# Padding between the SBUF buffers of a retention and feed-forward kernel

## What was changed

Six tensors that nothing reads or writes are declared between the others. A row `[P, n]` of float32 takes 4n bytes in each partition: 384, 128, 384, 64, 128 and 288 bytes. Everything behind such a gap moves up by that much. No instruction is added or taken away.

```diff
+        sb("gap0", [P, 96])
         w_hi_a = sb("w_hi_a", [P, EARLY * SLOT], F32R)
+        sb("gap1", [P, 32])
         w_lo_a = sb("w_lo_a", [P, EARLY * SLOT], F32R)
+        sb("gap2", [P, 96])
         x_hi = sb("x_hi", [P, KC, TOKENS], F32R)
         x_lo = sb("x_lo", [P, KC, TOKENS], F32R)
         stage = sb("stage", [P, 2, SLOT])
         lin = sb("lin", [P, 2, TB])
         g32 = sb("g32", [P, 2, TB])
+        sb("gap3", [P, 16])
         g_hi = sb("g_hi", [P, 2, TB], F32R)
         g_lo = sb("g_lo", [P, 2, TB], F32R)
         one = sb("one", [P, 1])
         three = sb("three", [P, 1])
+        sb("gap4", [P, 32])
         psum = ctx.enter_context(nc.psum_tensor("psum", [P, 8, BANK], F32))
...
         w_hi_b = sb("w_hi_b", [P, EARLY * SLOT], F32R)
+        sb("gap5", [P, 72])
         w_lo_b = sb("w_lo_b", [P, EARLY * SLOT], F32R)
```

## What the kernel has to compute

```python
for t in range(S):
    state = gamma[None, :, None, None] * state + np.einsum('bhd,bhe->bhde', k[:, :, t], v[:, :, t])
    y[:, :, t] = scale * np.einsum('bhd,bhde->bhe', q[:, :, t], state)
...
# layer 1: w_in 512 x 2048, w_out 2048 x 512
h = x @ w_in
g = np.maximum(h, 0.0) + np.log1p(np.exp(-np.abs(h)))
x = g @ w_out
...
# layer 2: the same sizes
h = x @ w_in
g = h * np.clip(h + 3.0, 0.0, 6.0) / 6.0
out = g @ w_out
```

## The kernel as it stood

| what | value |
|---|---|
| time, median of 3 | 600.44 us (599.83 to 600.54) |
| the profiled execution's own span | 599.4 us |
| PE (TensorE matmul) busy | 589.3 us, 98%, 2768 matmuls |
| PEld (weight load) busy | 483.0 us, 81% |
| DVE (VectorE) busy | 261.6 us, 44% |
| ACT (ScalarE) busy | 192.9 us, 32% |
| POOL (GpSimd) busy | 25.0 us, 4% |
| mean granted TensorE clock | 0.999 of full speed |
| chain that ended last | PE 92%, DMA 2%, ACT 2%, DVE 1% |

### One profiled run, no edit

How to read it: one execution, slowest core, us unless ns; L and a number is a source line. 1 busy time by engine, 2 the same in 40 slices (tenths; PEclk the granted TensorE clock), 3 DMA queues, 4 the chain that set the end, 5 groups by cost and what they waited for, 6 DMA issues and landing times.

```text
span 599.4 us, 7845 instructions
## 1 busy us (share of the span) xinstructions
PE 589.3 (98%) x2768; PEld 483.0 (81%) x2768; DVE 261.6 (44%) x444; ACT 192.9 (32%) x283; POOL 25.0 (4%) x24
## 2 busy tenths in 40 slices
PE   7989999999999999999999999999999999999997
PEld 6979788888788888788888888888888888888886
DVE  4788665443433323455545632332433232433321
ACT  4444555533533332555554311100301110310112
POOL 2535000000000000000000000000000000000000
PEclk9999999999999999999999999999999999999999
DMA  8965233320000000022332000000100000100001
GB/s 297 316 219 185 78 118 105 106 71 0 0 0 0 0 0 0 0 99 76 105 105 76 30 0 0 0 0 0 70 0 0 0 0 0 70 0 0 0 0 70
DMA packets 11961, 32.89 MB, mean 55 GB/s; under 512 B 1456, under 2 KB 1456, under 8 KB 11952
## 3 DMA queue, kind: packets, MB, share of 16 engines
q1 hardware_dynamic: 11952, 32.78, 15.8%
HBM read 29.63 MB, written 3.15 MB: 55 GB/s over the span
## 4 chain that ended last, share of the span: by engine, by line
PE 92%; DMA 2%; ACT 2%; DVE 1%; SPq 1%; issue 1%; POOL 0%; ACTq 0%; DVEq 0%; POOLq 0%
PE psum L566 29%; PE psum L568 29%; PE psum L567 29%; PE psum L510 2%; DMA table<-table_in 1%; DMA stage<-weights_in 1%; PE psum L552 1%; PE psum L534 1%; PE psum L544 1%; SPq L253 1%; DVE state L446 1%; ACT lin L375 0%; ACT q_diag L344 0%; DVE g L468 0%; ACT lin L373 0%
## 5 line engine op out<-in xcount | busy, mean ns | idle before, releaser
L379 ACT ACTIVATE lin<-psum,three 128x512 f32<-128x512 f32 x48 | 33.1, 689 | 221.2 <-PE psum L568 221.0
L468 DVE SCALAR_TENSOR_TENSOR g<-psum,lin 128x512 f32<-128x512 f32 x48 | 33.1, 690 | 132.3 <-ACT lin L375 132.3
L472 DVE SCALAR_TENSOR_TENSOR g<-lin,psum 128x512 f32<-128x512 f32 x48 | 33.0, 687 | 114.9 <-ACT lin L379 114.9
L566 PE MATMUL psum<-x_hi,w_hi_a 128*128 x192 | 75.2, 392 | 1.1 <-issue 0.7
L566 PE MATMUL psum<-x_hi,w_hi_b 128*128 x192 | 75.9, 396 | 0.0
L566 PE MATMUL psum<-g_hi,w_hi_b 128*128 128x512 f32 x192 | 75.9, 396 | 0.0
L567 PE MATMUL psum<-g_lo,w_hi_b 128*128 128x512 f32 x192 | 75.9, 396 | 0.0
L567 PE MATMUL psum<-x_lo,w_hi_b 128*128 x192 | 75.9, 396 | 0.0
L568 PE MATMUL psum<-g_hi,w_lo_b 128*128 128x512 f32 x192 | 75.9, 395 | 0.0
L568 PE MATMUL psum<-x_hi,w_lo_b 128*128 x192 | 75.9, 395 | 0.0
L568 PE MATMUL psum<-g_hi,w_lo_a 128*128 128x512 f32 x192 | 74.8, 390 | 0.0
(11 more groups left out here) (47 smaller groups left out, 703.1 us busy)
## 6 DMA issues: line engine op xcount, KB each, us to landing
stage<-weights_in SPq DMA_DIRECT2D x32, 512.0 KB, 3.3
qk<-qk_in SPq DMA_DIRECT2D x24, 256.0 KB, 5.2
kv<-kv_in SPq DMA_DIRECT2D x10, 512.0 KB, 5.9
out_t<-stage SPq DMA_DIRECT2D x12, 256.0 KB, 2.2
table<-table_in SPq DMA_DIRECT2D x1, 512.0 KB, 6.9
kv<-kv_in SPq DMA_DIRECT2D x2, 256.0 KB, 3.8
table<-table_in SPq DMA_DIRECT2D x1, 256.0 KB, 7.2
table<-table_in SPq DMA_DIRECT2D x1, 6.0 KB, 3.5
```

The costliest lines, as they stand in the source:

```text
L379: act.activation(lin[:, buf, :], hidden[buf], ACT.Relu, bias=three[:, 0:1]).then_inc(lin_ready, 1)
L468: dve.scalar_tensor_tensor(out=g32[:, buf, :], in0=hidden[buf], scalar=0.0, in1=lin[:, buf, :], op0=ALU.max, op1=ALU.add).then_inc(hidden_ ...
L472: dve.scalar_tensor_tensor(out=g32[:, buf, :], in0=lin[:, buf, :], scalar=6.0, in1=hidden[buf], op0=ALU.min, op1=ALU.mult).then_inc(hidden ...
L566: pe.matmul(to, w[0], x[0], start=start, stop=False)
```

## On the chip

About level: a run takes 0.42% more time than it did.

The padding makes the kernel slower by a little: 602.66 us (601.37 to 603.21, 6 runs) against 600.49 us (599.83 to 600.56, 6 runs), a ratio of 1.0042 with a 95% interval of 1.0031 to 1.0052.

A forecast was written before the change was run, and what follows sets the result against it. TensorE was taken to bound the kernel from the feed-forward stage on. From 600.4 us, the b half saves 7.1 us, and a possible further gain of 14.3 us would reach 579 us; forecast 592 us, range 570 to 608.

The forecast's parts named there:

- TensorE bounds the kernel after retention: From the feed-forward stage on: three matmul lines hold 87% of the chain of waits, with nothing between them.
- the 6.2 ns: Feed-forward matmuls: b half 233.1 ns against 226.9 in the a half, put down to 64 bytes of address phase.
- The price of 7.1 us: Feed-forward, b half: its 1,152 matmuls losing 6.2 ns each would save 7.1 us.
- The step that failed: Feed-forward: moving phases removes the present relation of both halves, so the b half loses its 6.2 ns, worth 7.1 us.
- a guess that no run bears out: Feed-forward: all 2,304 matmuls another 6.2 ns below 226.9 would save 14.3 us more, 579 us.
- The rival named in the prediction: Feed-forward: any offset from phase 0 costs, a half also 233.1 ns, 607.6 us; slower had chance 0.30.

The follow-up runs named there:

- the first map: Whole computation left out: TensorE alone runs 3,072 float32r matmuls, sets of 12 at each of 16 x 16 phase pairs; 226.7 ns at equal phases, 232.8 ns at 64 bytes.

## Looking back

### Why the prediction was wrong

The forecast was 592 us, a gain of 1.4%; the padding made the kernel 0.4% slower, 602.66 us against 600.49 us. In this section a tensor's phase is its start address in the partition modulo 512 bytes (modulo 256 where that is said), the spacing is the distance between the starts of two matmuls in a row, the a and b halves are the matmuls with weights from w_hi_a and w_lo_a or from w_hi_b and w_lo_b, and x and g are the moving operands (x_hi, x_lo and g_hi, g_lo). The three passes of a group are hi x hi, hi x lo and lo x hi; the third alone reads the low weights (w_lo_a or w_lo_b).

**The main cause.** The float32r matmuls of 512 columns averaged 226.7 ns only where weights and moving operand had the same address modulo 256 bytes in every matmul of the sequence. Before, that held in the a half; the padding ended it, and gave it to the b half in a part of its matmuls alone. The a half went from 227 to 232 ns, 5.2 us more over its 1,152 matmuls, and the b half only from 233.3 to 231.4 ns, 2.2 us less. Net 3.0 us in the feed-forward layers, 2.2 us in the measured times.

**What was right.** TensorE bounds the kernel after retention with nothing between its matmuls; the time is their number times their spacing; the 6.2 ns by which the spacing of the b half is longer come from 64 bytes of address phase, and not from the other engines. A kernel of matmuls alone, with every other engine idle, showed 226.7 ns at equal phases and 233 ns at 64 bytes. The price of 7.1 us for the b half's 6.2 ns was about right too: one gap of 448 bytes that brings its weights to the phase of everything else, in place of the six, gave 592.18 us, with 600.28 us for the kernel before run beside it, a ratio of 0.987, and turned 233.3 into 226.7 ns: 8.1 us less. That this is the forecast's 592 us doesn't make the forecast right: it is the time of another layout.

**The step that failed** is "It removes the present relation of both halves. The b half (1,152 matmuls) losing its 6.2 ns is worth 7.1 us". It took any other relation between weights and moving operand for as good as equality. The term of 7.1 us measured 2.2 us, and the a half, which the sum took to lose nothing, lost 5.2 us. The phases that the six gaps give are 0 and 128 for the a weights, 256 and 32 for the b weights, 0 and 64 for the two moving operands: not one of the four pairings (a or b weights with x or g) is equal modulo 256 in all its passes. These relations could have been worked out from the diff before the run; the prediction didn't do it for the kernel after. Alone, the b part of the change, which puts w_hi_b at equal phase modulo 256 but w_lo_b 32 bytes off, left the kernel at 599.6 us, ratio 0.9994. The same six gaps, resized so that all phases are equal modulo 256, gave 591.97 us, ratio 0.9865.

**Behind it stood a guess that no run bears out**, that the a half may gain another 6.2 ns below 226.9 ns once its phases are no longer equal. A table of 16 by 16 phases, measured with matmuls alone, has no mean below 226.6 ns: equality is the best of all, 192 bytes ahead comes next at 228.9 ns, the rest lie at 232 to 235 ns. So a spacing that depends on where weights and moving operand lie to each other is shown for float32r; that the weight load is what takes the time is not. In bf16 512 columns took the same 215.9 ns at 0, 32 and 64 bytes.

**The rival named in the prediction was nearer the truth**: phase 0 is good, any offset costs, the a half rises to 233.1 ns and the b half stays there, 607.6 us. Its direction and its account of the a half hold in the main (231.9 ns measured), with one correction: what counts is equality, not phase 0, since moving everything by 384 bytes gave 600.17 us, ratio 1.0001. It was too high by 4.9 us, most of it (1.5 ns on 2,304 matmuls, 3.5 us) because it charged 233.1 ns for every matmul, while the mixed phases average 231.6 ns.

**Why the losses are so broad.** Two effects that no price for each pair of operands gives. First, an odd pass among the three slows a neighbour too: with w_lo_a alone moved by 128 bytes off the other operands of the a half, the three passes on x took 227.7, 232.3 and 233.8 ns, though only the third had unequal phases. The a half averaged 231.3 ns and the kernel took 605.17 us, where a price for the odd third would have given 602.9. In the b part alone the odd pass was even the shortest, 228.4 ns, and the one ahead of it took 238.7. Second, after a step of 64 bytes back to equal phases it takes ten matmuls to return to 226.7 ns, and the kernel changes between its moving operands x and g every twelve: with g alone moved by 64 bytes, x, whose phases were still equal, rose to 230.1 and 230.8 ns, and the gain of equal phases was gone, 600.47 us.

**What stays open.** The runs show a rhythm that locks, not what stalls. Matmuls alone with narrower weights, or taking turns between two phases, didn't tell what waits for what, and at 448 columns 64 bytes apart are better than equal (202.2 against 206.7 ns). The measured loss of 2.2 us is a little under the 3.0 us of the feed-forward layers; the profiled times of retention vary by up to 2.8 us between kernels, and what the padding does to that stage is not settled.

### What to carry to other kernels

Where float32r matmuls of 512 columns run back to back, place every tensor that TensorE reads at the same address modulo 256 bytes, all weights and all moving operands alike; here two constant tensors of 4 bytes, which take 32 bytes each, were enough to break that, and one gap of 448 bytes behind them mended it (600.28 to 592.18 us). Work the relations out for every pair and every pass: the padding of this change made some equal and others not, and lost. Don't spread phases on a guess: measure a table of phases with matmuls alone first, for your own width and data type. When reading such a profile, take the distance between starts and compare groups of one shape; two levels at a full granted clock and without idle time were due to addresses here.

### What the runs showed of the hardware

- Float32r, 512 columns, full clock: 226.7 ns with equal phases modulo 256 bytes, 228.9 ns with the weights 192 bytes ahead, 232 to 235 ns at the other steps of 32 bytes. Distances that are multiples of 256 bytes, measured at six of them up to 8 KB, change nothing; 4 bytes cost 5.6 ns. At equal phases 336, 352, 384, 400 and 512 columns took 13.3 to 13.4 ns over 0.4167 ns a column.
- The spacing locks. After a return to equal phases from 64 bytes off, ten matmuls took 224 to 236 ns, then each step to the end of a group of 48 took 226.7 ns on average; after the changes of the first map one to seven steps were enough.
- One pass of three with unequal phases doesn't pay alone: steps of 227, 233 and 234 ns with the third 128 bytes off, 233, 239 and 228 ns with the third 32 bytes off.
- At phases 0 and 64 bytes apart the excess over 0.4167 ns a column lies between 13.3 and 20.0 ns for 400 to 512 columns and moves with the width too: equal phases have 13.3 to 13.5 at 336 to 400 columns, in steps of 16, and at 512, but 20.0 at 448.
- In bf16 the spacing of 512 columns is 215.9 ns at 0, 32 and 64 bytes.
- Neither VectorE, ScalarE nor the transfers disturb this: with equal phases the busy kernel holds 226.7 to 226.9 ns, where matmuls alone have 226.7.
